# Two 64-row products of a tile pair on opposite halves of TensorE's array

**Profile.** The page is one execution under the profiler, slowest core; times in us unless marked ns, Lnnn a source line. Parts: engine busy times, 40 slices in busy tenths (PEclk is TensorE's granted clock), DMA queues, the critical chain, the costliest instruction groups (busy, mean ns, idle before and its releaser), DMA issues.

```text
span 1260.0 us, 15048 instructions
## 1 busy us (share of the span) xinstructions
PE 1240.5 (98%) x5856; PEld 1031.4 (82%) x5856; DVE 1039.0 (82%) x911; ACT 1042.8 (83%) x1026; POOL 612.7 (49%) x270
## 2 busy tenths in 40 slices
PE   8999999999999999999999999999999999999987
PEld 7888888888888888888888888888888888878866
DVE  6678888887887888878788888878878888787898
ACT  6788888888888888888888888888888888888886
POOL 0054554455455445444545544554554454455575
PEclk9999999999999999999999999999999999999989
DMA  9200000000000000000000000000000000000000
GB/s 212 64 14 1 21 7 1 26 1 27 1 1 27 1 26 2 1 26 1 27 1 18 10 1 26 1 27 1 1 27 1 27 1 1 14 1 14 1 1 25
DMA packets 24147, 21.37 MB, mean 17 GB/s; under 512 B 1715, under 2 KB 22797, under 8 KB 24077
## 3 DMA queue, kind: packets, MB, share of 16 engines
q1 hardware_dynamic: 23933, 20.32, 6.0%
q10 hardware_dynamic: 144, 0.10, 0.0%
HBM read 14.12 MB, written 6.29 MB: 16 GB/s over the span
## 4 chain that ended last, share of the span: by engine, by line
PE 94%; DVE 4%; ACT 1%; issue 1%; DMA 1%; SPq 0%; DVEq 0%
PE h L916 44%; PE acc L938 9%; PE acc L939 9%; PE acc L945 9%; PE acc L955 9%; PE acc L956 9%; PE h L858 2%; PE h L874 1%; DVE hi L730 1%; PE h L886 1%; PE acc L916 1%; PE h L885 1%; DMA pol<-in_moe_w_in 1%; DVE den L736 0%; DVE den L742 0%
## 5 line engine op out<-in xcount | busy, mean ns | idle before, releaser
L916 PE MATMUL h<-xs,wa 128*128 128x512 f32 x2520 | 602.2, 390 | 5.0 <-DVE pol L742 2.2
L410 POOL TENSOR_TENSOR den<-den,rec 128x1024 f32<-128x1024 f32 x123 | 297.1, 2416 | 626.2 <-DVE den L742 413.7
L916 PEld LDWEIGHTS h<-xs,wa 128*128 128x128 f32 x2520 | 471.3, 188 | 107.9 <-DVE pol L750 4.9
L415 POOL TENSOR_TENSOR lo<-den,rec 128x1024 fp32r<-128x1024 f32 x122 | 294.8, 2417 | 0.0
L730 DVE SCALAR_TENSOR_TENSOR hi<-pol,coef_a,rec 128x1024 fp32r<-128x1024 f32 x118 | 151.5, 1284 | 117.2 <-issue 75.4
L938 PE MATMUL acc<-hi,wb 128*128 128x512 f32 x496 | 197.3, 398 | 1.6 <-DVE hi L730 1.6
L955 PE MATMUL acc<-lo,wb 128*128 128x512 f32 x496 | 193.4, 390 | 0.7 <-POOL lo L415 0.7
L939 PE MATMUL acc<-hi,wb 128*128 128x512 f32 x496 | 193.3, 390 | 0.0
L956 PE MATMUL acc<-lo,wb 128*128 128x512 f32 x496 | 193.1, 389 | 0.0
L491 ACT ACTIVATE rec<-h 128x1024 f32<-128x1024 f32 x123 | 126.4, 1027 | 75.8 <-PE h L916 75.8
L756 DVE TENSOR_TENSOR lo<-h,hi 128x1024 fp32r<-128x1024 f32 x127 | 155.0, 1220 | 35.7 <-ACT hi L552 34.4
(11 more groups left out here) (136 smaller groups left out, 1017.8 us busy)
## 6 DMA issues: line engine op xcount, KB each, us to landing
out<-out_tok SPq DMA_DIRECT2D x15, 384.0 KB, 2.8
spare<-in_x SPq DMA_DIRECT2D x16, 247.5 KB
rec<-in_moe_w_out SPq DMA_DIRECT2D x4, 384.0 KB, 10.4
spare<-in_x SPq DMA_DIRECT2D x16, 82.5 KB
spare<-in_x SPq DMA_DIRECT2D x16, 78.0 KB
pol<-in_moe_w_out SPq DMA_DIRECT2D x3, 384.0 KB, 9.8
den<-in_moe_w_in SPq DMA_DIRECT2D x2, 512.0 KB, 10.5
rec<-in_moe_w_in SPq DMA_DIRECT2D x4, 256.0 KB, 9.9
```

What stands on the lines that cost most here:

```text
L410: nc.gpsimd.tensor_tensor(den_of(n)[:, :], den_of(n)[:, :], rec_of(n)[:, :], ALU.mult).then_inc(s_den, 1)
L415: nc.gpsimd.tensor_tensor(lo2[n % 2][:, :], den_of(n)[:, :], rec_of(n)[:, :], ALU.mult).then_inc(s_lo2, 1)
L916: return T.matmul(dst[:, half, :], lhs, xs[m][:, part, :], start=(j == 0), stop=(j == 4))
```

**Timings so far.**

- median of two runs: 1261.4 us
- the profiled execution: 1260.0 us (its span)
- TensorE matmuls, busy: 1240.5 us, 98%, 5856 instructions
- TensorE weight loads, busy: 1031.4 us, 82%
- VectorE, busy: 1039.0 us, 82%
- ScalarE, busy: 1042.8 us, 83%
- GpSimd, busy: 612.7 us, 49%
- the up projections' matmuls (L916) into `h`, busy: 602.2 us, mean 390 ns each
- TensorE's share of the chain that ended last: 94%

**Computes.**

```python
# x: (2, 4096, 192), weight: (8, 7); w_in: (192, 2048), w_out: (2048, 192), 8192 tokens
w = softmax(weight, axis=-1)                       # one row of 7 taps a head, 24 channels each
x = causal_conv(x, w).reshape(8192, 192)           # depthwise over the tokens
h = x @ w_in1;  x = np.maximum(0.01 * h, h) @ w_out1
h = x @ w_in2
P = a[0] + a[1] * h + a[2] * h**2 + a[3] * h**3
Q = 1.0 + abs(b[0]) * abs(h) + abs(b[1]) * h**2
return (P / (Q + 1e-06)) @ w_out2                  # all in float32
```

**Patch.** The last of the five products of a tile multiplied `wa[m][:, 3]`, the low parts of the last 64 channels' weights on both halves of the rows, by the stacked high and low parts of x. Now it multiplies by the high part alone, in 64 rows: the pair's first tile uses rows 0 to 63 and its second tile rows 64 to 127. The product of low weight and low x is left out. The high part of x has to lie on both halves of the partitions, so ScalarE copies it once more for each block and layer into `xs_again`. The two 64-row matmuls stand behind the eight others of a pair. To make room, `fold` is dropped, and its uses move to `out_cm`, for which VectorE waits once more in a block.

```diff
-        fold = sb("fold", [P, COLS])
+        xs_again = sb("xs_again", [P, COLS], F32R)
+        x2_rest = out_cm[DR:P, 1, :]
...
             def split_x2(c):
                 act.wait_ge(s_acc1, STEPS * c + STEPS)
                 wait(act, s_h2, STEPS * c)
                 nc.scalar.activation(xs[1][:, 0:3:2, :], acc[0][:, :, :], ACT.Copy).then_inc(s_x2_hi, 1)
+                act.wait_ge(s_x2_hi, c + 1)
+                nc.scalar.activation(xs_again[DR:P, :], xs[1][0:DR, 2, :].bitcast(F32), ACT.Copy).then_inc(s_x2_again, 1)
...
                 nc.scalar.activation(xs[0][DR:P, 2, :], front_ps(c)[DR:P, 1, ::-1], ACT.Copy).then_inc(s_xt_hi, 1)
+                act.wait_ge(s_xt_hi, 2 * c + 2)
+                nc.scalar.activation(xs_again[0:DR, :], xs[0][DR:P, 2, :].bitcast(F32), ACT.Copy).then_inc(s_xt_again, 1)
...
-                V.tensor_tensor(fold[DR:P, :], acc[0][0:DR, 1, :], xs[1][0:DR, 2, :].bitcast(F32),
+                wait(dve, s_ot, c - 1)
+                V.tensor_tensor(x2_rest, acc[0][0:DR, 1, :], xs[1][0:DR, 2, :].bitcast(F32),
                                 ALU.subtract).then_inc(s_x2_low, 1)
...
             def up(m, pair0, dst, ready, done):
 
                 def term(half, j):
                     f = 2 * (pair0 % STEPS) + half
-                    w = [wa[m][:, i, f * P:(f + 1) * P] for i in range(4)]
-                    lhs, part = ((w[0], 0), (w[1], 0), (w[0], 1), (w[2], 2), (w[3], 2))[j]
-                    return T.matmul(dst[:, half, :], lhs, xs[m][:, part, :], start=(j == 0), stop=(j == 4))
+                    w = [wa[m][:, i, f * P:(f + 1) * P] for i in range(3)]
+                    lhs, part = ((w[0], 0), (w[1], 0), (w[0], 1), (w[2], 2))[j]
+                    return T.matmul(dst[:, half, :], lhs, xs[m][:, part, :], start=(j == 0), stop=False)
+
+                def low_weights():
+
+                    ready(4)
+                    for half in range(2):
+                        f = 2 * (pair0 % STEPS) + half
+                        here = slice(half * DR, (half + 1) * DR)
+                        x_hi = xs[m][here, 2, :] if half != m else xs_again[here, :]
+                        last = T.matmul(dst[:, half, :], wa[m][here, 3, f * P:(f + 1) * P], x_hi,
+                                        start=False, stop=True)
+                    return last
...
-                        for j in range(5):
+                        for j in range(4):
                             if half == 0:
                                 ready(j)
-                            last = term(half, j)
-                last.then_inc(done, 1)
+                            term(half, j)
+                low_weights().then_inc(done, 1)
```

More of the change, by code:

```diff
@@ L112, in conv_mlp_mlp @@
         one = sb("one", [P, 1])
-        inside = fold[0:CROWS, 0:CYC * K]
-        diagonal = fold[0:CROWS, P:P + 2 * K - 1 + K * CYC + K]
+        inside = out_cm[0:CROWS, 0, 0:CYC * K]
+        diagonal = out_cm[0:CROWS, 1, 0:2 * K - 1 + K * CYC + K]
         diagonals = bass.AP(diagonal.tensor, diagonal.offset,
-                            [[COLS, CROWS], [1, 2 * K - 1], [K, CYC + 2]])
+                            [[2 * COLS, CROWS], [1, 2 * K - 1], [K, CYC + 2]])
         same_all = same[:, :]
@@ L191, in conv_mlp_mlp @@
         s_xt_lo = sem("xt_lo")
+        s_xt_again = sem("xt_hi_rest_on_lower_rows")
+        s_x2_again = sem("x2_hi_rest_on_upper_rows")
         s_h1 = sem("h1_in_psum")
@@ L719, in split_x2 @@
                                 ALU.subtract).then_inc(s_x2_lo, 1)
-                V.tensor_tensor(fold[DR:P, :], acc[0][0:DR, 1, :], xs[1][0:DR, 2, :].bitcast(F32),
+                wait(dve, s_ot, c - 1)
+                V.tensor_tensor(x2_rest, acc[0][0:DR, 1, :], xs[1][0:DR, 2, :].bitcast(F32),
                                 ALU.subtract).then_inc(s_x2_low, 1)
                 dve.wait_ge(s_x2_low, c + 1)
-                V.tensor_tensor(xs[1][DR:P, 2, :], acc[0][DR:P, 1, :], fold[DR:P, :], ALU.add).then_inc(s_x2_lo, 1)
+                V.tensor_tensor(xs[1][DR:P, 2, :], acc[0][DR:P, 1, :], x2_rest, ALU.add).then_inc(s_x2_lo, 1)
             def quotient_hi(n):
@@ L899, in xt_ready @@
                     pe.wait_ge(s_xt_lo, 2 * c + 2)
+                if j == 4:
+                    pe.wait_ge(s_xt_again, c + 1)
             def x2_ready(n, j):
@@ L908, in x2_ready @@
                     pe.wait_ge(s_x2_lo, 2 * c + 2)
+                if n % STEPS == 0 and j == 4:
+                    pe.wait_ge(s_x2_again, c + 1)
             def up(m, pair0, dst, ready, done):
```

**Outcome.** Slower: a run takes 3.5% more time than it did.

The kernel after took 1306.93 us (median of two runs, 1306.92 to 1306.94), the kernel before 1261.4 us: a ratio of 1.0353 with a 95% interval of 1.032 to 1.0386. The change costs 45.5 us, 3.5%.

A forecast was written before the change was run, and what follows sets the result against it. The prediction took TensorE to bound the kernel: 1261 us, less 58 for nine slots per up projection, plus 8 for new waits, gives 1211 us, with a range of 1200 to 1266 us.

The forecast's parts named there:

- TensorE sets the pace: From 100 to 1150 us TensorE is busy 1048.8 of 1050 us; each matmul gone from its queue saves 0.225 us.
- the new waits: With VectorE and ScalarE at 87 or 88% of the shorter span, some short new waits, 5 to 10 us together.
- Concurrency: An up projection's last two matmuls, 64 rows each on opposite array halves into different banks, stream at the same time.
- A projection costs nine slots, and the loads fit under them: Each of 256 up projections takes nine slots, 57.6 us less in all; two weight loads, about 0.095 us each, fit under one.
- The strongest way to slower: Array empties before and after each half-height pair: 0.555 us in place of 0.45, 27 us more, 1288 us; slower by over 2%: 0.15.
- The copies: 32 added ScalarE copies of 64x512, about 0.6 us each, 19 us in all, on an engine with 170 us slack.

**Why the prediction was wrong.**

**The main cause.** The kernel got slower because TensorE can't pass from 128-row to 64-row products and back without a gap, and the change makes it do so 256 times. At each passage the next product's weights aren't loaded ahead: the load starts together with its own matmul, 0.32 us behind the start of the last full product where products normally start 0.227 us apart (one slot). From the last full product ahead of the pair to the second one behind it the trace has 1.09 us where four slots, 0.908 us, stood before: 0.18 us more, times 256, is 46 us, against 45.5 us measured. With the same products in 128 rows and everything else of the change kept, the kernel took 1270.9 us in place of 1306.9; with the copies left out as well it took 1260.3 us. With a second trip into the 64-row form and back in 253 of the projections it took 1465.4 us, 158 us more, where a trip with its product, 0.63 us, times 253 is 159 us.

**TensorE sets the pace: right for the kernel before, but with a margin that I didn't look for.** The prediction valued every product that disappears at a slot, 58 us in all, took 170 us of ScalarE's idle time for slack, and put the new waits at 5 to 10 us. Idle time is a sum over an engine, and the limit is a loop over three. Layer 2's activation goes from GpSimd to ScalarE to VectorE and back in 8.79 us a pair, and TensorE's 40 products a pair (ten for each up and each down projection of the two layers) take 9.08 us. With one product of each up projection left out, no change of height and no copies, the kernel took 1243.3 us and not 1203: of the 58 us promised for nine slots only about 18 were to be had, even free of all gaps. With the copies it took 1249.8 us, so the waits that the sum put at 8 us were 46 us. This step was wrong too; it would have spoilt the forecast of 1211 us even had the gaps been free, but it doesn't make the kernel slower.

**Concurrency: right.** The forecast's central mechanism holds. The two halves start within 0.01 us of each other, leaving one of them out saved 3 us of 1307, and putting both on the same half of the array cost 57 us, which is 256 slots of 0.225 us. The Trainium skill, TensorE: Matmul & The Clock Gate, section The mechanism (of packing small matmuls), says that matmuls on different row groups start about 4 ns apart; the trace agrees, with 604.33 and 604.34 us at one pair, 610.72 twice at another, and 3 ns in the middle of all 256.

**A projection costs nine slots, and the loads fit under them: the step that failed.** The sum put the passage from 128 to 64 rows and back at nothing. It costs 0.40 us a projection, against the 0.227 us saved. For the loads I argued from rows in which transposes and matmuls, all of 128 rows, pass every 0.095 us. Those rows have no change of height, so they say nothing of loads across one. The second load, which I asked about, was not in the way: with one 64-row product alone the kernel still took 1304.2 us, and two products on the same half cost no more than their slots. What was in the way is the first load on each side of the change. It starts with its own matmul, going in 0.32 us behind the last full product's start and coming out 0.43 us behind the pair's, and that matmul's record is 0.50 us long in place of 0.39.

**The strongest way to slower: the right mechanism, too small.** The prediction's rival, an array that has to run empty before and after each pair, came to 0.105 us a projection, 27 us, 1288 us. It counted 0.165 us on each side for emptying and nothing for loading. The trace shows 0.32 - 0.227 = 0.09 us before the load starts, which I take for the emptying (the profile shows only the late start), and about 0.10 to 0.11 us of load that nothing covers, at each side: 0.40 us for both, less the slot of 0.227 us that concurrency saves, is 0.17 to 0.18 us. The Trainium skill, TensorEngine Tiling (Array Packing), section Tiling Modes, says that changing the mode drains the engine; the trace agrees in that each change starts 0.09 us late. It says nothing of loads across a change, and they are the larger half. The prediction gave slower by over 2% a chance of only 0.15, although no row spoke against this way.

**The copies: wrong in kind, harmless here.** They were taken as busy time on an engine with slack. Where TensorE runs at its old pace they cost about 10 us (1270.9 us with them, 1260.3 us without, products in 128 rows both times), because each stands on the path from an up projection to the polynomial that releases the next one. In the kernel after they cost 2 us at the most (1304.8 us with the first block's alone, 1306.9 us with all; the intervals overlap), since TensorE had become slower still.

**What to carry to other kernels.**

Two 64-row products side by side cost one slot, but going into that form and back costs about 0.40 us, nearly two slots of 512 columns. One pair to a trip loses; two pairs came out even (1258.9 against 1260.3 us, with an interval that holds no change); more to a trip wasn't tried. Before a saving on the busiest engine is multiplied out, time one lap of the loop that the other engines run, and compare it with that engine's step: here it was 8.79 against 9.08 us a pair, and over a block of eight pairs only 1.4 us could be gained of the 3.6 us taken from TensorE. And a short instruction on an engine with idle time is judged by what stands behind it in the program, not by the engine's busy share.

**What the runs showed of the hardware that was not expected.**

- Weight loads run ahead of matmuls within the 128-row form and within the 64-row form, but never across the change (256 of 256 pairs in the kernel after). At both ends the load starts with its own matmul, whose record is 0.50 us in place of 0.39.
- At the change the next load and matmul start about 0.09 us late, which is taken for the array's emptying; it is not the 0.165 us by which records of neighbouring matmuls overlap.
- 96 rows behave like 128 in this: no gap, loads ahead (609.02 us for the matmul at 609.24). Yet 512 products of 96 rows cost 6.7 us more than the same in 128 rows (1277.6 against 1270.9 us), in starts a few nanoseconds further apart; the cause is open.
- TensorE's busy share was 98% before, 99% after and 97% in the kernel with nine slots and no copies, whose chain ran for 71% of the span outside TensorE, because records of 0.39 us cover starts up to 0.39 us apart. The number of matmuls in a fixed stretch (4903 and 4719 in 1050 us) showed what the share hid.
